# Attention: whole-array TensorE work first in each step, then scores and values

**Profiler page.** One profiled execution on the slowest core, in us unless ns is written; L12 is line 12 of the kernel. 1 busy time (PEld: TensorE's weight loads), 2 busy tenths in 40 slices (PEclk: granted clock), 3 DMA queues, 4 the chain that ended last, 5 costly groups with the idle time before them and its releaser, 6 DMA issues.

```text
span 1969.9 us, 40272 instructions
## 1 busy us (share of the span) xinstructions
PE 1840.4 (93%) x11549; PEld 1497.5 (76%) x11604; DVE 603.9 (31%) x1296; ACT 470.7 (24%) x812; POOL 896.2 (45%) x839
## 2 busy tenths in 40 slices
PE   6998667999999999999999999997799996999997
PEld 4776446888888888888888888765688885888886
DVE  4677792222222222222222222204322221222221
ACT  2554201222222222222222222221022221222221
POOL 3657336355362633626336282160277638616310
PEclk8998789999999999999999999999699998999999
DMA  8886803333242432424224252171033323313100
GB/s 172 224 215 173 300 0 91 69 80 90 59 111 39 103 67 58 107 39 106 64 59 106 41 128 36 22 234 55 17 108 124 105 69 121 114 40 99 43 29 7
DMA packets 100664, 183.49 MB, mean 93 GB/s; under 512 B 19260, under 2 KB 27452, under 8 KB 100608
## 3 DMA queue, kind: packets, MB, share of 16 engines
q1 hardware_dynamic: 67808, 105.09, 18.2%
q0 software_dynamic: 24672, 58.75, 14.0%
q10 hardware_dynamic: 8128, 18.88, 2.8%
HBM read 137.05 MB, written 51.12 MB: 96 GB/s over the span
## 4 chain that ended last, share of the span: by engine, by line
PE 87%; DVE 5%; issue 3%; SPq 2%; DMA 1%; POOL 1%; ACT 0%; POOLq 0%; DVEq 0%; ACTq 0%
PE psQ L1176 11%; PE psQ L1178 11%; PE psS L1176 11%; PE psQ L1177 11%; PE psS L1178 11%; PE psS L1177 11%; PE psT L1203 5%; PE psX L1167 3%; PE psO L1136 2%; PE psT L1087 1%; PE psS L1153 1%; PE psO L1240 1%; DMA vraw<-in_v_dram 1%; PE psS L1100 1%; DVE oh_hi L793 1%
## 5 line engine op out<-in xcount | busy, mean ns | idle before, releaser
L1176 PE MATMUL psS<-W,xh 128*128 x976 | 393.3, 403 | 22.5 <-POOL W L449 17.9
L1176 PE MATMUL psQ<-W,hh 128*128 x976 | 393.3, 403 | 3.6 <-DVE hl L942 3.6
L1178 PE MATMUL psS<-W,xl 128*128 x976 | 383.7, 393 | 0.0
L1177 PE MATMUL psS<-W,xh 128*128 x976 | 383.1, 392 | 0.0
L1178 PE MATMUL psQ<-W,hl 128*128 x976 | 382.8, 392 | 0.0
L1177 PE MATMUL psQ<-W,hh 128*128 x976 | 380.9, 390 | 0.0
L507 POOL DMA_INDIRECT x<-y,scol x79 | 126.0, 1596 | 510.0 <-issue 259.0
L942 DVE TENSOR_TENSOR hl<-psT,hh 128x512 fp32r<-128x512 f32 x244 | 157.2, 686 | 636.4 <-ACT hh L656 636.4
L449 POOL TENSOR_TENSOR W<-raw,W 128x512 f32 x256 | 330.4, 1301 | 0.0
L642 ACT ACTIVATE y<-psQ,w_all 128x512 f32<-128x512 f32 x122 | 83.9, 688 | 616.6 <-PE psQ L1178 616.6
L1176 PEld LDWEIGHTS psS<-W,xh 128*128 128x128 f32 x976 | 185.1, 190 | 58.9 <-issue 24.0
(11 more groups left out here) (180 smaller groups left out, 1835.7 us busy)
## 6 DMA issues: line engine op xcount, KB each, us to landing
raw<-in_moe_w_dram SPq DMA_DIRECT2D x256, 256.0 KB, 2.7
kraw<-in_k_dram SPq DMA_DIRECT2D x8, 1152.0 KB
vraw<-in_v_dram SPq DMA_DIRECT2D x8, 1152.0 KB
x<-zeros SPq DMA_DIRECT2D x36, 256.0 KB, 3.0
x2t<-x ACTq DMA_DIRECT2D x36, 256.0 KB, 3.8
qb<-in_q_dram SPq DMA_DIRECT2D x8, 1024.0 KB, 12.1
x<-xa ACTq DMA_DIRECT2D x16, 512.0 KB, 8.5
xg<-x,gcol POOLq DMA_INDIRECT x122, 3.9
```

The costliest lines, as they stand in the source:

```text
L1176: pe.matmul(o, a, hi, start=(c == 0), stop=False)
L1177: pe.matmul(o, a, lo, start=False, stop=False)
L1178: last = pe.matmul(o, b_, hi, start=False, stop=(c == count - 1))
```

**Timings so far.**

- median of 3 runs: 1978.37 us (1977.75 to 1989.36)
- profiled execution: 1971.94 us, span 1969.9 us
- TensorE matmul busy: 1840.4 us (93%)
- VectorE busy: 603.9 us (31%)
- ScalarE busy: 470.7 us (24%)
- GpSimd busy: 896.2 us (45%)
- chain that ended last: TensorE 87%, VectorE 5%
- its lines in attention: values 2%, transposes of probabilities 1%, scores 1%

**Computes.**

```python
def _attn_ref(q, k, v):                      # (8, 8, 576, 64) each
    B, H, S, D = q.shape
    pool = 8
    Sp = S // pool                           # 72
    scale = 1.0 / np.sqrt(D)
    k_p = k.reshape(B, H, Sp, pool, D).mean(axis=3)
    v_p = v.reshape(B, H, Sp, pool, D).mean(axis=3)
    scores = scale * np.matmul(q, k_p.transpose(0, 1, 3, 2))
    scores = scores - np.max(scores, axis=-1, keepdims=True)
    attn = np.exp(scores)
    attn = attn / (np.sum(attn, axis=-1, keepdims=True) + 1e-09)
    return np.matmul(attn, v_p).astype(np.float32)

def reference(**kwargs):
    ...
    x = np.ascontiguousarray(attn_out.transpose(0, 2, 1, 3)).reshape(B * S, H * D)
    x = _moe_ref(x=x, **moe_kwargs)          # top 2 of 8 experts, 4608 tokens, 512 -> 1024 -> 512
    return _moe2_ref(x=x, **moe2_kwargs)     # top 1 of 8 experts, gated
```

**Change tried.** Before, a step had the order: probabilities, scores, queries, keys and values work of the next batch, two zero products, values product. Now it is: probabilities, queries, keys and values work, two zero products (into the scores' bank, once the previous difference is out of it), scores, values product. The two zero products between the wait for `xa` and the values product are gone. For the first batch the pooled values are transposed and gated behind the scores, as before.

```diff
--- before.py
+++ after.py
@@ -1087,20 +1087,6 @@
                         t = pe.transpose(psT[0:SP, u // 4, u % 4 * P:(u % 4 + 1) * P],
                                          prob[:, (i + 1) % 2, n * SP:(n + 1) * SP], ident[:])
                     t.then_inc(pt_done, 1)
-                if tile(i + 3):
-                    pe.wait_ge(qT_ready, i + 4 + PRIMED)
-                    pe.wait_ge(diff_ready, i + 3 + PRIMED)
-                    for lo, hi, b in parts(i + 3):
-                        if i + 3 == first(b):
-                            pe.wait_ge(kT_ready, 4 * b + 4 + PRIMED)
-                    for n, u, hd in sorted(units(i + 3), key=lambda unit: unit[0] % 4):
-                        a, c = divmod(n, 4)
-                        rows = slice(a * D, (a + 1) * D)
-                        for lo, hi, b in quarters(i + 3):
-                            t = pe.matmul(psS[lo:hi, a, c * SP:(c + 1) * SP],
-                                          qT[rows, (i + 3) % 2, hd // 2 if tail(i + 3) else c, lo:hi],
-                                          kd[rows, b % 2, hd, :], start=True, stop=True)
-                    t.then_inc(s_done, 1)
                 if tile(i + 4):
                     pair, j = divmod(i + 4, PR)
                     pe.wait_ge(qT_ready, i + 4 + PRIMED)
@@ -1117,16 +1103,34 @@
                 for b in range(B):
                     if b and i in (first(b) - 5, first(b) - 4):
                         keys(b, i - first(b) + 5)
-                    if i == first(b) - 3:
+                    if b and i == first(b) - 3:
                         values(b)
-                    if i == first(b) - 2:
+                    if b and i == first(b) - 2:
                         gated(b)
+                if tile(i + 3):
+                    pe.wait_ge(diff_ready, i + 3 + PRIMED)
+                    keep_warm(2, psS[:, 0, :])
+                    pe.wait_ge(qT_ready, i + 4 + PRIMED)
+                    for lo, hi, b in parts(i + 3):
+                        if i + 3 == first(b):
+                            pe.wait_ge(kT_ready, 4 * b + 4 + PRIMED)
+                    for n, u, hd in sorted(units(i + 3), key=lambda unit: unit[0] % 4):
+                        a, c = divmod(n, 4)
+                        rows = slice(a * D, (a + 1) * D)
+                        for lo, hi, b in quarters(i + 3):
+                            t = pe.matmul(psS[lo:hi, a, c * SP:(c + 1) * SP],
+                                          qT[rows, (i + 3) % 2, hd // 2 if tail(i + 3) else c, lo:hi],
+                                          kd[rows, b % 2, hd, :], start=True, stop=True)
+                    t.then_inc(s_done, 1)
+                if i == -3:
+                    values(0)
+                if i == -2:
+                    gated(0)
                 if i < -1:
                     keep_warm(6, psO[:, 0, :])
                 if tile(i + 1):
                     pe.wait_ge(xa_ready, i + 1 + PRIMED)
                     pe.wait_ge(lgh_done, i + 1 + PRIMED)
-                    keep_warm(2, psO[:, 0, :])
                     pe.wait_ge(pT_ready, i + 2 + PRIMED)
                     for lo, hi, b in parts(i + 1):
                         if i + 1 == first(b):
```

**Forecast.** The prediction took TensorE's chain of waits to set the pace in attention, about 4.4 to 4.9 us a step. Its terms, -5 - 2.5 + 4 - 3, gave about -6 and a forecast of 1972 us, from 1963 to 1983.

**Effect.** Change in run time: +1.2%.

The changed kernel takes 2006.81 us (median of 4 runs, 1998.55 to 2008.81), the kernel before 1978.24 us in the same comparison: a ratio of 1.0123, 95% interval 1.0078 to 1.0168. It is slower by a good 1%; the medians are 28.6 us apart.

What follows compares the result with a forecast made beforehand.

Steps and rivals of the forecast that it cites:

- the return from pieces to the whole array: Attention chain, query transposes behind the 64x64 scores: 0.15 us extra per step, dropped in 32 steps, a gain of 5 us.
- going straight from scores to values: Attention chain, values entered from scores in pieces, not from zero products: up to 5 us gained if cheaper, half counted.
- 4 us of stall: Attention steps with key sums: VectorE needs 5.24 us, TensorE is back after about 4.5; 0.7 lost in six steps.
- a gain of 3 us: Attention, one kp pair slowed to 7.63 us against 1.29 beside GpSimd: earlier steps may miss this, half of 6.3 counted.
- The prediction's way to a slower kernel: Attention: later key sums stall TensorE every batch (4 us) and meet GpSimd's additions twice more (2 x 6.3), about 1990 us.

**Why the prediction was wrong.**

**The main cause.** Scores later in the step put VectorE's key sums later, and there they ran at the same time as GpSimd's value additions, in five of six key steps where it had been one. VectorE's key sums stand still while a GpSimd addition runs: a pair of 1.29 us took up to 7.62 us, and ended 0.54 us behind GpSimd's additions of 4.83 and 2.67 us. TensorE, which transposes those sums next, waited 25.7 us for them (before: 4.9), and behind five of these waits it ran mostly at 1.2 GHz for 6 to 12 us. Shown from three sides: with GpSimd made to wait for the key sums, the changed kernel fell from 2006.8 to 1971.2 us; with an extra GpSimd addition placed on the key sums, the old order rose from 1980.5 to 2009.1 us (placed elsewhere: 1980.3); with the key sums moved ahead of the maximum, the changed kernel took 1967.8 us.

The Trainium skill says in "SBUF — State Buffer", section "Who interferes with whom", that a VectorE instruction with two SBUF inputs contends with a GpSimd instruction that reads SBUF, and that the later one blocks until the first is through. The trace agrees: both VectorE additions of a key step, `ksum` and `kp`, have both inputs in SBUF and were held up, while the difference of the scores, whose first input `psS` is in PSUM, took its usual 0.76 us under a GpSimd addition that had begun 0.10 us before it:

```profile
197.36 4.50 POOL L427 TENSOR_TENSOR vsum<-vraw 72x2048 f32<-72x2048 f32 x1 [3.64 <-DMA vraw<-in_v_dram]
197.46 0.76 DVE L759 TENSOR_TENSOR diff<-psS,mx 128x576 f32<-128x576 f32 x1
198.13 4.82 DVE L704 TENSOR_TENSOR ksum<-ksum 72x1024 f32<-72x1024 f32 x1
```

**Right in the step: the return from pieces to the whole array costs 0.15 us.** The prediction put the query transposes' extra 0.15 us down to their place behind the scores. Behind other whole-array work they went from 0.59 to 0.44 us, and the step from 4.63 to 4.48. Over 32 steps that is the 5 us that were forecast; a gain of 5 us in the whole time was not seen in any run.

**Wrong, small: half of another 5 us, 2.5 us, for going straight from scores to values.** Scores stayed at 0.66 and values at 1.28 us. Values behind the 64x64 scores took as long as values behind whole-array products. The Trainium skill states in "TensorEngine Tiling (Array Packing)", section "Key Properties", that changing the tiling mode drains TensorE. The trace agrees as far as it goes, with 0.15 us for the return and no saving from 64x64 to 72x64; that a drain is what the 0.15 us pays for is not shown.

**About right: 4 us of stall because VectorE gets the scores later.** The mechanism is there, with no collision needed: with GpSimd made to wait, TensorE still waited 1.08 us for the key sums in five steps, 5.4 us in all. Another 3.5 us went on waits for the pooled values, which that very wait makes later. With the key sums moved ahead of the maximum as well, the two waits fell to 0.2 and 0.8 us and the time by 8.0 us.

**The step that failed: collisions between the key sums and GpSimd were counted as a gain of 3 us.** The prediction saw the pair that took 7.63 us in the old trace, named GpSimd as the cause, and then took it as an accident that earlier steps might miss. Instead there were four more of them. It did not ask where the change moves the key sums in the step. They start 3.07 us behind the transposes of probabilities before and 3.94 us behind them after, 0.87 us later. First before, then after:

```profile
147.43 0.87 PE psT L1087 x8
...
150.50 1.22 DVE ksum L704
```

```profile
116.42 0.87 PE psT L1087 x8
...
120.36 1.22 DVE ksum L704
```

In the old trace the value additions began 0.4 to 2.2 us behind the end of the key sums in three of six steps, 0.03 and 0.56 us before that end in two, and 0.45 us before the start of `kp` in one, the one that was held up. The margin was about the size of the shift in most steps. Where it was larger, more than the shift was at work: in the first collision after, a margin of 2.21 us went because the key sums began 2.16 us later on the clock of the span and the values landed 1.29 us earlier, for a reason that no run shows. In two of the five steps after, GpSimd's last additions were released by the values product of that very step, 0.1 us before the key sums. The prediction's way to a slower kernel had the mechanism, with two more collisions at 6.3 us each and about 1990 us. There were four more, and it left out the clock, although the old trace shows 0.50 for 8 us behind its one collision.

**The balance of the span.** For the two traced executions, TensorE's wait for `kp` grew by 25.7 - 4.9 = 20.8 us. Stretches at the low clock behind such waits: the changed kernel has five, 12, 9, 9, 6 and 10 us long at a granted clock of 0.59, 0.62, 0.51, 0.72 and 0.53, by estimate a loss of about 19 us (length times what is missing to 1.00); the old one has one, 8 us at 0.50, a loss of 4. That is 15 us more, so about two fifths of the loss is the clock. Less the 5 us of shorter steps and some 2 us of smaller waits, it makes 29 us; the spans differ by 26.6.

**Open.** With the key sums first and GpSimd waiting, the new order took 1963.2 us, the old order with GpSimd waiting 1963.5. Where the 5 us of the shorter steps go in that pair was not found. About 1 us of it goes ahead of the steps: in the four traces of each order the first values product starts at 38.0 to 38.7 us with the old order and at 39.0 to 40.1 with the new. Nor is the pair like for like: the old order was not run with the key sums moved as well.

**What to carry to other kernels.**

An order on TensorE also sets when VectorE's side jobs run. Before moving scores by a microsecond, look at what VectorE does behind them, and at what GpSimd does at that time: additions with both inputs in SBUF should not overlap on the two engines where TensorE waits for one of them. One semaphore wait on GpSimd, or an earlier place for the key sums, kept them apart here. An operation that takes several times its usual duration in one row of the old trace is a cost that the next change can multiply: find its condition, and ask how far each other instance is from it.

**What the hardware showed that was not expected.**

A VectorE addition held up by GpSimd shows as busy time, not as a wait: twelve `kp` additions show 39.5 us with the extra GpSimd addition on the key sums, where 7.7 us is the undisturbed sum. It can lose twice in a row, since the second of a pair is held up again by GpSimd's next addition (8.02 us for a pair that takes 1.29). GpSimd can be held up as well. Its long addition lost little, 4.83 and 4.93 us against 4.54, but a short one of 1.27 us took 2.24 when a key sum had begun before it.

One semaphore wait on GpSimd made the old kernel both faster in the median, 1980.5 to 1963.5 us, and steadier, from a spread of 31 us over 24 runs to one of 9 us over 9 runs. That the old kernel's spread comes from collisions that some executions meet and others miss fits this, but single executions were not traced for it.
